# First expert of a routed layer: six weight staging buffers, and the order of gathers and low halves

### Which function is being tuned?

```python
y[:, :, t] = np.einsum('bhd,bhde->bhe', rt, state + cur)
state = w[None, :, :, None] * state + np.einsum('bhd,bhe->bhde', kt, vt)
...
logits = x @ w_gate                      # N = 3072 tokens, D = 384, E = 8
order = np.argsort(-logits.flatten())    # a token goes to one expert, an expert takes N // E
for e in range(E):
    mask = assigned == e
    h = np.maximum(x[mask] @ w1[e], 0.0) # w1[e] is 384 x 1024
    out[mask] = h @ w2[e]                # w2[e] is 1024 x 384
...
a = x @ w_a; b = x @ w_b                 # 384 x 1536
return a * b @ w_out
```

### What was edited?

- The first expert's w1 chunks 3, 4 and 5 land in three spare buffers (two in `os_`, one in `ga`, both unused until later in that expert), so six chunks can be under way at once. Their landings have semaphores of their own.
- For the first expert GpSimd issues w1 chunks 0 to 4, then the three token gathers, then chunk 5, then w2. Before, it issued chunks 0 to 2, split chunk 0, issued chunk 3, split chunk 1, issued chunk 4, and then the tokens.
- VectorE makes the low halves of chunks 0 to 7; before, GpSimd made those of 0 and 1.
- Sixteen increments of an unused semaphore stand ahead of GpSimd's wait for the first row numbers (`PAD`).
- The three updates that close an expert (`route_close`: `is_open`, `chosen`, `lid`) stand after `route_slots` instead of ahead of it.
- The copy of the logits of tile 22 stands ahead of the store of tile 23, and two memsets stand ahead of the wait for the last logits.
- GpSimd has a drain ahead of the last expert's store.

```diff
@@ -282,13 +283,13 @@
-        TOKENS_AT_0, TOKENS_AT = 4, 6
+        TOKENS_AT = 6
...
-        BY_DVE, BEFORE_TOKENS = range(2, 8), range(2, 5)
+        BY_DVE, BEFORE_TOKENS = range(0, 8), range(0, 5)
@@ -317,13 +318,33 @@
+        os_flat = os_[:, :, :].rearrange("p t d -> p (t d)")
+        spare = [os_flat[:, 0:WIDE], os_flat[:, WIDE:2 * WIDE],
+                 ga[:, :, :].rearrange("p q t -> p (q t)")[:, 0:WIDE]]
+        assert W1C == 2 * STAGES
+
+        def in_spare(m, k):
+
+            return m == 0 and STAGES <= k < W1C
+
+        def parts_of(m, k):
 
             s = k % STAGES
             if k < W1C:
                 c, o = k * WIDE // F, k * WIDE % F
-                return wst[:, s, :], w1_2[:, 0, c, o:o + WIDE], w1_2[:, 1, c, o:o + WIDE]
+                return (spare[s] if in_spare(m, k) else wst[:, s, :],
+                        w1_2[:, 0, c, o:o + WIDE], w1_2[:, 1, c, o:o + WIDE])
             return wst[:, s, 0:D], w2_2[:, 0, k - W1C, :], w2_2[:, 1, k - W1C, :]
+
+        def landings(m, k):
+
+            s = k % STAGES
+            if m == 0:
+                return 16 * (k // STAGES if k >= W1C else 1)
+            return 16 * (m * len(range(s, CHUNKS, STAGES)) - 1 + k // STAGES + 1)
+
+        def landed(m, k):
+            return spare_landed[k % STAGES] if in_spare(m, k) else wst_landed[k % STAGES]
@@ -478,48 +499,69 @@
 
             def gather_weights(m, k):
 
-                if k >= STAGES:
+                if m == 0 and W1C <= k < W1C + STAGES:
+                    pool.wait_ge(w_split, 1 + (k - W1C + 1))
+                elif k >= STAGES and not in_spare(m, k):
                     pool.wait_ge(w_split, 1 + (m * CHUNKS + (k - STAGES + 1)))
                 else:
                     pool.wait_ge(w_split, 1 + m * CHUNKS)
                 pool.sem_inc(pool_go, 1)
...
-                    pool.indirect_dma_start(wst[:, k % STAGES, :], None, w1_rows,
+                    pool.indirect_dma_start(parts_of(m, k)[0], None, w1_rows,
...
-                                            ).then_inc(wst_landed[k % STAGES], 16)
+                                            ).then_inc(landed(m, k), 16)
...
-            def split_weights(m, k, first):
-                s = k % STAGES
-                uses = len(range(s, CHUNKS, STAGES))
-                pool.wait_ge(wst_landed[s], m * (16 * uses) + 16 * (k // STAGES + 1))
+                                            ).then_inc(landed(m, k), 16)
+
+            def split_weights(m, k):
+                pool.wait_ge(landed(m, k), landings(m, k))
+                if m == 0:
+                    pool.wait_ge(w_split, 1 + k)
                 pool.sem_inc(pool_go, 1)
-                src, hi, lo = parts_of(k)
-                if k not in (BY_ACT_0 if first else BY_ACT):
+                src, hi, lo = parts_of(m, k)
+                if k not in (BY_ACT_0 if m == 0 else BY_ACT):
                     pool.tensor_copy(hi, src).then_inc(w_hi, 1)
                 pool.wait_ge(w_hi, m * CHUNKS + (k + 1))
                 pool.tensor_tensor(lo, src, hi.bitcast(F32), ALU.subtract).then_inc(w_split, 1)
 
-            def prepare(m, first):
+            def gather_tokens(m):
+                pool.wait_ge(ids_ready, m + 1)
+                pool.wait_ge(xg_turned, 1 + m * DC)
+                pool.sem_inc(pool_go, 1)
+                for t in range(CT):
+                    pool.indirect_dma_start(xg[:, t, :], None, x_rows,
+                                            bass.IndirectOffsetOnAxis(ap=ids_next[:, t:t + 1], axis=0)
+                                            ).then_inc(xg_landed[t], 16)
+
+            def prepare_first():
+
+
+                for _ in range(PAD):
+                    pool.sem_inc(pool_go, 1)
+                pool.wait_ge(rows_ready, 1)
+                for k in range(W1C - 1):
+                    gather_weights(0, k)
+                gather_tokens(0)
+                gather_weights(0, W1C - 1)
+                for k in range(W1C, CHUNKS + 2):
+                    if k < CHUNKS:
+                        gather_weights(0, k)
+                    if k - 2 > BY_DVE[-1]:
+                        split_weights(0, k - 2)
+
+            def prepare(m):
 
 
                 pool.wait_ge(rows_ready, m + 1)
                 for k in range(CHUNKS + 2):
                     if k < CHUNKS:
                         gather_weights(m, k)
-                    if k >= 2 and not (first and k - 2 in BY_DVE):
-                        split_weights(m, k - 2, first)
-                    if k == (TOKENS_AT_0 if first else TOKENS_AT):
-                        pool.wait_ge(ids_ready, m + 1)
-                        pool.wait_ge(xg_turned, 1 + m * DC)
-                        pool.sem_inc(pool_go, 1)
-                        for t in range(CT):
-                            pool.indirect_dma_start(xg[:, t, :], None, x_rows,
-                                                    bass.IndirectOffsetOnAxis(ap=ids_next[:, t:t + 1], axis=0)
-                                                    ).then_inc(xg_landed[t], 16)
+                    if k >= 2:
+                        split_weights(m, k - 2)
+                    if k == TOKENS_AT:
+                        gather_tokens(m)
 
@@ -531,10 +573,11 @@
-            prepare(0, True)
+            prepare_first()
             for i in range(E - 1):
-                prepare(i + 1, False)
+                prepare(i + 1)
                 store(i)
+            pool.drain()
             store(E - 1)
@@ -656,10 +699,10 @@
 
 
             dve.wait_ge(s_cpool, CP_ALL + 1)
-            dve.wait_ge(lg_ready, NT)
             dve.memset(is_open[:, :], 1.0)
             dve.memset(lid[:, :], BIG).then_inc(hole_step, 1)
             dve.wait_ge(hole_step, 1)
+            dve.wait_ge(lg_ready, NT)
 
@@ -819,6 +862,8 @@
                 for q, no in ((0, tok_tile), (1, tok_part)):
                     dve.tensor_tensor(shares[:, q], share_of[:, :, :],
                                       no[:, :].rearrange("p (o j) -> p o j", o=1).to_broadcast([P, CT, NT]), ALU.mult)
+
+            def route_close(m):
 
                 dve.tensor_tensor(is_open[:, :], is_open[:, :], member[:, :], ALU.subtract)
@@ -898,6 +943,7 @@
                         dve.wait_ge(o_flushed, 1 + i)
                         dve.tensor_copy(ids_now[:, :], ids_next[:, :]).then_inc(now_ready, 1)
                     if more and c == 4 + PARTS:
+                        route_close(i + 1)
                         route_ids(i + 1)
                         assert not search or made[0] == CHAIN
@@ -916,14 +962,13 @@
             route_places(0)
...
+            route_close(0)
             route_ids(0)
             for k in BY_DVE:
                 if k == BEFORE_TOKENS[-1] + 1:
                     route_keys(1)
                     lower_tokens(0)
-                if k == BY_DVE[0]:
-                    dve.wait_ge(w_split, 1 + k)
-                src, hi, lo = parts_of(k)
+                src, hi, lo = parts_of(0, k)
                 dve.wait_ge(w_hi, k + 1)
                 dve.tensor_tensor(lo, src, hi.bitcast(F32), ALU.subtract).then_inc(w_split, 1)
@@ -996,10 +1041,12 @@
                 if n >= 1:
                     copy_turned(n - 1)
                 upper_raw(n)
+                if n == NT - 1:
+                    copy_logits(n - 1)
                 store(n)
                 if n + 1 < NT:
                     copy_sums(n + 1)
-                if n >= 1:
+                if 1 <= n < NT - 1:
                     copy_logits(n - 1)
@@ -1381,6 +1426,7 @@
...
+PAD = 16
```

More of the change, by code:

```diff
@@ L224, in attention_moe_bilinear @@
         wst_landed = [sem(f"wst_landed{n}") for n in range(STAGES)]
+        spare_landed = [sem(f"spare_landed{n}") for n in range(STAGES)]
         w_hi = sem("w_hi")
@@ L318, in updates @@
             return n // TPB * STATES + min(n % TPB, STATES)
-        def parts_of(k):
+        os_flat = os_[:, :, :].rearrange("p t d -> p (t d)")
[5 more added lines that the diff above has]
+        def parts_of(m, k):
             s = k % STAGES
@@ L486, in gather_weights @@
                 if k < W1C:
-                    pool.indirect_dma_start(wst[:, k % STAGES, :], None, w1_rows,
+                    pool.indirect_dma_start(parts_of(m, k)[0], None, w1_rows,
                                             bass.IndirectOffsetOnAxis(ap=rows_i[:, k:k + 1], axis=0)
-                                            ).then_inc(wst_landed[k % STAGES], 16)
+                                            ).then_inc(landed(m, k), 16)
                 else:
-                    pool.indirect_dma_start(wst[:, k % STAGES, 0:D], None, w2_rows,
+                    pool.indirect_dma_start(parts_of(m, k)[0], None, w2_rows,
                                             bass.IndirectOffsetOnAxis(ap=rows_i[:, k:k + 1], axis=0)
-                                            ).then_inc(wst_landed[k % STAGES], 16)
-            def split_weights(m, k, first):
-                s = k % STAGES
```

(10 more changed lines are left out.)

### What does the profiler show before the change?

The page is one execution under the profiler, slowest core; times in us unless marked ns, Lnnn a source line. Parts: engine busy times, 40 slices in busy tenths (PEclk is TensorE's granted clock), DMA queues, the critical chain, the costliest instruction groups (busy, mean ns, idle before and its releaser), DMA issues.

```text
span 888.7 us, 17857 instructions
## 1 busy us (share of the span) xinstructions
PE 829.6 (93%) x7237; PEld 797.9 (90%) x7237; DVE 533.8 (60%) x1271; ACT 234.0 (26%) x494; POOL 435.9 (49%) x449
## 2 busy tenths in 40 slices
PE   6999994269999999999999999999999999999994
PEld 5999994159999999999999999999999999999994
DVE  6677665668676767677757675776676423632221
ACT  2333330022232213222322232223222322331221
POOL 5788771364167317731771277037713770575001
PEclk9999997569999999999999999999999999999998
DMA  9999940130122112201210131013101320121000
GB/s 172 223 242 214 209 109 20 37 116 19 36 60 66 37 37 68 61 33 37 80 54 28 37 88 47 27 39 88 45 27 49 87 63 1 60 84 54 1 1 27
DMA packets 94017, 61.72 MB, mean 69 GB/s; under 512 B 79344, under 2 KB 83952, under 8 KB 93936
## 3 DMA queue, kind: packets, MB, share of 16 engines
q0 software_dynamic: 11008, 34.61, 13.1%
q1 hardware_dynamic: 78640, 21.25, 12.3%
q10 hardware_dynamic: 4288, 4.72, 1.6%
HBM read 51.13 MB, written 9.44 MB: 68 GB/s over the span
## 4 chain that ended last, share of the span: by engine, by line
PE 87%; DVE 5%; issue 3%; POOL 2%; DMA 1%; ACT 1%; ACTq 0%; POOLq 0%; DVEq 0%
PE bank L1259 41%; PE bank L1333 17%; PE bank L1302 10%; PE bank L1093 2%; PE bank L1115 2%; PE bank L1315 2%; PE bank L1282 2%; PE bank L1104 1%; DVE mask_mem L688 1%; PE bank L1074 1%; PE bank L1081 1%; PE bank L1319 1%; PE bank L1142 1%; PE bank L1199 1%; PE bank L1127 1%
## 5 line engine op out<-in xcount | busy, mean ns | idle before, releaser
L1259 PE MATMUL bank<-act,w_all 128*128 128x384 f32 x1584 | 295.9, 338 | 0.0
L1259 PEld LDWEIGHTS bank<-act,w_all 128*128 128x128 f32 x1584 | 275.3, 188 | 0.0
L487 POOL DMA_INDIRECT wst<-in_moe_w,rows_i x48 | 53.4, 1112 | 244.8 <-DVE rows_i L758 189.8
L1333 PE MATMUL bank<-w_all,gs 128*128 128x384 f32 x864 | 167.4, 337 | 0.3 <-DVE gs L881 0.3
L504 POOL TENSOR_TENSOR w<-wst,w 128x384 fp32r<-128x384 f32 (+1 forms) x106 | 130.7, 1233 | 43.8 <-ACT w L1022 38.1
L1333 PEld LDWEIGHTS bank<-w_all,gs 128*128 128x128 f32 x864 | 150.0, 188 | 0.6 <-DVE gs L881 0.6
L1302 PE MATMUL bank<-hs,w 128*128 128x384 f32 x576 | 113.1, 340 | 0.0
L878 DVE TENSOR_TENSOR ga<-ga,bank 128x384 f32<-128x384 f32 x96 | 53.0, 552 | 86.4 <-PE bank L1259 77.5
L1302 PEld LDWEIGHTS bank<-hs,w 128*128 128x128 f32 x576 | 100.6, 188 | 0.0
L1043 ACT ACTIVATE gs<-ga 128x384 fp32r<-128x384 f32 x96 | 50.5, 526 | 189.2 <-DVE ga L878 189.2
L1259 PE MATMUL bank<-act,w 128*128 128x384 f32 x504 | 98.6, 339 | 0.0
(11 more groups left out here) (180 smaller groups left out, 1029.7 us busy)
## 6 DMA issues: line engine op xcount, KB each, us to landing
kt<-in_k SPq DMA_DIRECT2D x24, 192.0 KB, 4.3
rt<-in_r SPq DMA_DIRECT2D x24, 192.0 KB, 4.9
vt<-in_v SPq DMA_DIRECT2D x24, 192.0 KB, 5.0
x_rows<-xs ACTq DMA_DIRECT2D x24, 192.0 KB, 3.6
raw<-in_moe_w_a SPq DMA_DIRECT2D x6, 384.0 KB, 5.0
raw<-in_moe_w_b SPq DMA_DIRECT2D x6, 384.0 KB, 5.2
raw<-in_moe_w_out SPq DMA_DIRECT2D x6, 384.0 KB, 4.5
wst<-in_moe_w,rows_i POOLq DMA_INDIRECT x112
```

The source lines that it names most:

```text
L487: pool.indirect_dma_start(wst[:, k % STAGES, :], None, w1_rows, bass.IndirectOffsetOnAxis(ap=rows_i[:, k:k + 1], axis=0)).then_inc(wst_lan ...
L1259: last = pe.matmul(dst, wt(a), mv(b), start=(n == 0 and (a, b) == (0, 0)), stop=(n == len(pairs) - 1 and (a, b) == (1, 0)))
L1333: last = pe.matmul(acc[t][:, 0:D], gs2[:, c % 2, a, t * P:t * P + P], wo2[:, b, c, :], start=(c == 0 and (a, b) == (0, 0)), stop=(c == FFC ...
```

### How fast was the old version?

| what | before |
|---|---|
| median of 3 runs | 891.52 us (891.46 to 892.04) |
| the profiled execution: time, span | 890.64 us, 888.7 us |
| TensorE matmuls busy over the span | 829.6 us (93%) |
| VectorE, ScalarE, GpSimd busy | 533.8, 234.0, 435.9 us |
| 146.0 to 166.0 us: TensorE busy, granted clock | 8.19 of 20.0 us, 0.50 |
| 166.0 to 188.4 us: TensorE busy, granted clock | 4.07 of 22.4 us, 0.50 |
| 188.4 to 205.0 us: TensorE busy, granted clock | 16.6 of 16.6 us, 0.90 |
| 205.0 to 300.0 us: TensorE busy, granted clock | 94.59 of 95.0 us, 1.00 |

### What did the forecast say?

TensorE was taken to wait for data until the first product at 188.37 us; three terms together bring that to 182.8 us, 5.5 us earlier; with part given back, 5.2 us: 886.3 us, between 885.0 and 888.3 us.

### Faster or slower?

Faster: a run takes 1.2% less time than it did.

The kernel after takes 881.42 us (median of 4 runs, 880.61 to 882.45) and the kernel before 891.78 us (median of 4 runs): the ratio is 0.988, with a 95% interval of 0.9865 to 0.9895. That is 10.4 us, twice the 5.2 us of the forecast, and outside its range.

The account below looks back on a forecast made before the run.

Parts of the forecast that it names:

- The padding and the drain lie in idle time of GpSimd: nothing.: On GpSimd: the sixteen increments and the extra drain fall where it is idle and change the time by nothing.
- Whatever brings first_up forward should come off the end nearly whole: First expert's first product, start 188.37 us: TensorE is full from there, so nearly all of 5.5 us earlier is gained.
- The first two terms: End of attention, 0.8 us, and route_close moved behind the one-hots, token numbers 0.5 us earlier.
- Logit copy and memsets: End of attention: copy ahead of the store some 0.6 us earlier, two memsets 0.2 us: 0.8 us.
- Closing the expert behind the one-hots: route_close, at 170.46 us ahead of the one-hots, hides behind them in a wait for TensorE: token numbers 0.5 us earlier.
- The third term: First token gather, at 180.76 us behind GpSimd's splits and buffer waits, would start at about 175.2 us, after the token numbers.
- the 1.66 us of before: Two weight gathers landed 1.66 us apart, slower than GpSimd issues; queued ones may hold tokens up by 0 to 0.6 us.
- the five gathers are made by the time the numbers are ready: First expert: five weight gathers are issued by the time the token numbers are ready, at about 174.4 us.
- The worst case: Eight or nine gathers overfill GpSimd's queue; tokens as late as before, chunk 5 delays first_up's third step about 2 us: 893.5 us.

### Why was the prediction half of the truth?

The measured gain of 10.4 us has two causes of comparable size: in the profiled executions the first product of the first expert starts 5.09 us earlier, of which 3.44 us are left at the last scatter, and the stretch from the last scatter's start to the end is 4.96 us shorter. The second, which the prediction priced at nothing, is the drain that ends the program on GpSimd: 5.21 us in the kernel before, after all data had landed, and 0.29 us in the kernel after, because the extra drain had taken 4.31 us in a stretch of some 60 us where GpSimd had nothing to do. The kernel before with that one drain added, and nothing else, took 887.37 us against 892.8 us; the kernel after with it replaced by a semaphore increment took 885.08 us on the same chip, where the added drain alone was worth 0.56% (interval 0.34 to 0.77%) and the rest of the change 0.78% (0.60 to 0.96%). A part of that 0.78% is the drain's too: the closing drain was 0.65 us shorter there than in the kernel before (4.56 against 5.21 us), for a reason that no run shows.

Point by point:

- "The padding and the drain lie in idle time of GpSimd: nothing." This is the step that failed. The drain does lie in idle time, but it takes over what the closing drain would have taken at the end of the program: 4.31 us in idle time and 0.29 us at the end, against 4.56 us at the end without it. The page's chain of waits could not show it, as it ends with the last scatter. A stretch without any work at the end of the span could have: from 884.0 to 888.7 us no engine and no DMA is busy.
- The padding's half of that sentence failed too. Without the sixteen increments GpSimd's first gather starts 3.19 us behind the row numbers in place of 1.01 us. A load of GpSimd's code shows in the trace of before between 167 and 168 us, behind the row numbers, and in that of after between 143 and 145 us, in idle time. Without the padding the tokens wait for the five gathers, and the way from the end of attention to the first product is 45.73 us in place of 43.24 us: 2.5 us that the prediction took as nothing. In the whole time it can't be told: 1.0 us between two profiled executions, and medians of 882.15 us (ratio 0.9882) against 881.42 us (ratio 0.988).
- "Whatever brings first_up forward should come off the end nearly whole": less than that in the profiled execution, where 1.65 us of the 5.09 us were gone by the last scatter: 1.13 us because TensorE ran 5.9 us at half clock after its restart in place of 3.4 us, some 0.4 us because it waited one more time for VectorE's masks. This is not shown to be a price of the change. With the extra drain replaced by an increment, the first product started as early (183.17 us), TensorE ran only 3.7 us at half clock, and the stretch from the first product to the last scatter took 691.95 us, against 692.19 us before and 693.84 us after. In the four other kernels that make every gather it took 692.59 to 693.31 us. So the executions spread by 2 us here and the profiled one of after is at the slow end.
- The first two terms came out near their size. Logit copy and memsets: 0.8 us predicted, 0.81 us measured (3.39 to 2.58 us from `xs` to the search). Closing the expert behind the one-hots: 0.5 us predicted, 0.7 us measured (32.82 to 32.12 us from the search's start to the token numbers), but 0.31 us of it is the last step, which took 0.47 us beside a low half on GpSimd and 0.16 us where VectorE makes these low halves, also in the old order; the new order gave about 0.4 us.
- The third term came out right partly by luck. It laid the late token gather, 5.12 us behind the numbers, to GpSimd's splits and the buffers, and with both gone it is 0.83 us. But with both gone and the padding out, the first token gather still starts 2.98 us behind the numbers, as it stands behind five gathers that end 2.7 us late. About half of the 4.3 us won here was the padding's.
- The first product was forecast at 182.8 us, or up to 0.6 us later, and came at 183.28 us, with attention ending 0.61 us later in that execution; over all eight kernels `xs` starts between 139.28 and 140.50 us, and in no order that follows the change. From the end of attention it came 5.70 us earlier, and no queue held the tokens up: 4.95 us from the third token gather to the product, 4.93 us before. Two chunks in a row were split as little as 1.19 us apart (171.96 to 173.15 us), so the 1.66 us of before was no limit of a queue.
- That the five gathers are made by the time the numbers are ready held narrowly: two take 1.78 and 1.96 us beside VectorE's one-hots, and the fifth ends at 174.66 us, the numbers at 174.74 us. The Trainium skill, in "GPSIMD Engine Reference", section "Specifications", lists GpSimd's SBUF interfaces as shared with VectorE, with contention when VectorE's instruction has two SBUF inputs. The one-hot compares two SBUF operands, and the trace agrees in that the gathers beside it are the long ones.
- The worst case, nine gathers that overfill a queue, did not come.

What held the tokens up was more than one thing. With the low halves moved to VectorE alone (and the extra drain in), GpSimd idled for 3.69 us until a buffer came free, and the first product came only 1.1 us earlier. The logit copy with the memsets gave 0.8 us, the spare buffers with the new order some 1.2 us more, and the padding the last 2.5 us. The sizes hold for this order of steps; the spare buffers and the padding were not tried each alone.

### What carries over to other kernels?

Look at the end of the span, behind the last row of the chain: where some microseconds pass with no engine and no DMA busy, an engine's closing drain may be what they are, and a drain put into an earlier idle stretch of that engine, behind the bulk of its work, takes most of it off the end. When an engine must answer fast after a long wait, look whether its first instruction starts late with "issue" as the only reason; a code load may stand there, and idle instructions ahead of the wait can move it: sixteen did here, for 2.5 us up to the first product, though the medians do not tell it. When a product is brought forward out of a half-clock stretch, look in more than one execution when the clock rises: with the first product within 0.6 us of the same time it rose 3.7, 5.4 or 5.9 us behind it, which is worth up to 1.1 us and is easily taken for an effect of the change.

### What did the runs show of the hardware?

- GpSimd's closing drain took 5.21 us (before), 4.56 us (after, without the extra one), 1.93 us (extra drain ahead of the last expert's preparation), 0.29 us (extra drain ahead of the last store) and 8.56 us (a third of the gathers left out). Two drains in a row take together what one takes: 4.97 + 0.29 = 5.26 us against 5.21 us in the kernel before, and 4.31 + 0.29 = 4.60 us or 2.68 + 1.93 = 4.61 us against 4.56 us in the kernel after. The one of 4.31 us stood at once behind the work and the one of 4.56 us behind a wait of 62 us and three scatters, so waiting does not shorten it. What sets its length was not found. The Trainium skill, in "VectorE: DVE Perf Modes", section "The DRAIN you can't avoid", tells of drains around a program that last about 12 ns on every engine. The trace of before agrees at the start for every engine but GpSimd (7 to 10 ns; GpSimd 188 ns) and disagrees at the end, where the measured times decide: 0.12 us on SyncE, 0.52 us on ScalarE, 0.60 us on VectorE, 1.86 us on TensorE's queue and 5.21 us on GpSimd. Only GpSimd's lies behind the last data.
- A code load of GpSimd, met by an engine that had just been released, cost 2.2 us: 3.19 us from the row numbers to the first gather in place of 1.01 us. The Trainium skill, in "Runtime: NRT & Kernel Launch", section "Instruction fetch mechanics", calls the cost of crossing a code block mostly hidden and gives blocks of 16 KiB. Here it was hidden where the padding had moved it into idle time, and not where it fell on the first gather; the queue of the loads seen there moved 24 packets with 0.20 MB, some 8 KB each.
- TensorE, busy without a gap from its restart, ran at half clock for 3.4 us (before), 4.0 us (before, with the extra drain), 4.8 us (the same, with the low halves on VectorE), 5.9 us (after), 3.7 us (after, without the extra drain), 5.4 us (after, with that drain earlier) and 3.6 us (after, without the padding).
